# How the expert tiles' rows of x are fetched and turned: two gathers of whole rows and TensorE in place of eight gathers of quarter rows and VectorE

### What is the reference?

```python
def _moe2_ref(x, modality_id, w_gate, modality_bias, w1, w2):    # x: (4608, 512), 8 experts, F = 1024
    logits = x @ w_gate + modality_bias[modality_id]
    e_idx = np.argmax(logits, axis=1)
    ...
    for e in range(E):
        mask = e_idx == e
        h = np.maximum(x[mask] @ w1[e], 0.0)
        out[mask] = gate_w[mask, None] * (h @ w2[e])

def reference(**kwargs):
    attn_out = _attn_ref(...)                                     # pooled attention, (8, 8, 576, 64)
    x = attn_out.transpose(0, 2, 1, 3).reshape(4608, 512)
    x = ((x @ w1) * (x @ w2)) @ w3 @ w_out
    return _moe2_ref(x, ...)
```

### What does the change do?

The rows of tiles 2 and later are gathered as those of tiles 0 and 1: two indirect DMAs of 128 whole rows into `xg`. TensorE transposes them with `turn_x`, called in `mul_y` of the tile before, after f = 4 of the second half; ScalarE and VectorE then split them out of PSUM (`hi_xt`, `lo_xt`). The table of quarter indices (`iq`, with its round trip through `acc_rows`) and VectorE's `turn_rows` and `lo_turned` are gone.

```diff
@@ -564,15 +552,6 @@
             store_meta(B)
 
 
-            sp.wait_ge(rows_ready, 1)
-            sp.dma_start(acc_rows, acc[:, :]).then_inc(acc_out, 16)
-            sp.wait_ge(acc_out, 16)
-            for half in range(2):
-                sp.wait_ge(gathered[2 + half], 16)
-            for i in range(QUARTERS):
-                sp.dma_start(iq[Q * i:Q * (i + 1), :, :],
-                             acc_rows.rearrange("(g t) e -> t g e", t=Q)).then_inc(iq_in, 16)
-
             sp.wait_ge(runs_ready, 1)
             with sp.Fori(1, TILES) as t:
                 new = sp.value_load(new_i[0:1, bass.ds(t, 1)], min_val=0, max_val=1)
...
@@ -727,32 +706,20 @@
             bring_meta(1)
 
 
-            pool.wait_ge(acc_added, STAGES)
-            for i in range(QUARTERS):
-                pool.memset(q_row[Q * i:Q * (i + 1), :], float(i)).then_inc(iq_made, 1)
-            pool.wait_ge(rows_ready, 1)
-            pool.wait_ge(iq_in, 16 * QUARTERS)
-            pool.wait_ge(iq_made, QUARTERS)
-            pool.tensor_scalar(iq[:, :, :], iq[:, :, :], float(QUARTERS), q_row[:, 0:1], ALU.mult,
-                               ALU.add).then_inc(iq_made, 1)
-
             def gather(t, r):
 
                 pool.wait_ge(xg_turned, t - 1)
                 pool.wait_ge(meta_copied, t - 1)
                 col = pool.value_load(col_i[0:1, bass.ds(t, 1)], min_val=0, max_val=EK - 2)
-                pool.wait_ge(iq_made, QUARTERS + 1)
                 pool.wait_ge(rows_ready, 1)
-                pool.tensor_copy(idx_c[:, 2 * r:2 * r + 2], acc[:, bass.ds(col, 2)])
-                pool.tensor_copy(idx_q[:, r, :, :], iq[:, :, bass.ds(col, 2)]).then_inc(idx_copied, 1)
+                pool.tensor_copy(idx_c[:, 2 * r:2 * r + 2], acc[:, bass.ds(col, 2)]).then_inc(idx_copied, 1)
                 pool.wait_ge(rows_ready, 1)
                 pool.wait_ge(idx_copied, t)
-                for g in range(W // Q):
-                    half, n = g // QUARTERS, g % QUARTERS
+                for n in range(2 * r, 2 * r + 2):
                     pool.indirect_dma_start(
-                        out=xq[:, r, g, :], out_offset=None, in_=x_quarters,
-                        in_offset=bass.IndirectOffsetOnAxis(ap=idx_q[:, r, n, half:half + 1], axis=0)).then_inc(
-                            quarters_in[r], 16)
+                        out=xg[:, n, :], out_offset=None, in_=x_rows,
+                        in_offset=bass.IndirectOffsetOnAxis(ap=idx_c[:, n:n + 1], axis=0)).then_inc(
+                            gathered[n], 16)
                 bring_meta(r)
 
             def scatter(t, r):
...
@@ -771,7 +738,8 @@
                 scatter(t, r)
                 if more:
 
-                    pool.wait_ge(quarters_in[r], 16 * (W // Q) * (s + 1))
+                    for n in range(2 * r, 2 * r + 2):
+                        pool.wait_ge(gathered[n], 16 * (s + 2))
                     pool.wait_ge(meta_in[r], 32 * (s + 2))
 
             pool.wait_ge(index_ready, 1)
...
@@ -943,12 +911,12 @@
                 pe.matmul(route_bank(b)[:, TB:TB + EK], ohr[:, g % 2, :], ohc[:, g % 2, :], start=(g == 0),
                           stop=(g == G - 1)).then_inc(tabled, 1)
 
-            def turn_x(t):
+            def turn_x(r, uses):
 
                 pe.wait_ge(ident_made, 1)
                 for half, bank in enumerate(xt_banks):
-                    pe.wait_ge(gathered[2 * t + half], 16)
-                    rows = xg[:, 2 * t + half, :].rearrange("p (k c) -> p c k", c=KC)
+                    pe.wait_ge(gathered[2 * r + half], 16 * uses)
+                    rows = xg[:, 2 * r + half, :].rearrange("p (k c) -> p c k", c=KC)
                     for n in range(KC):
                         mm = pe.transpose(bank[:, n, :], rows[:, n, :], ident[:, :])
                 mm.then_inc(xg_turned, 1)
...
@@ -982,7 +950,7 @@
                     for at in TABLE_AT.get(n, ()) if b else ():
                         table(b - 1, at)
                     if b == B and n == 6:
-                        turn_x(0)
+                        turn_x(0, 1)
 
             def mul_h(t, runs, between=None):
 
...
@@ -1028,7 +996,12 @@
             def step(t, r, s, more):
                 runs = pe.value_load(run_i[0:1, bass.ds(t, 1)], min_val=1, max_val=E)
                 mul_h(t, runs)
-                mul_y(t, runs)
+
+                def turn_next(half, f):
+                    if half and f == 4:
+                        turn_x(1 - r, s + 1 + r)
+
+                mul_y(t, runs, turn_next if more else None)
 
 
             def after_h(f):
...
@@ -1045,7 +1018,7 @@
 
             def after_y(half, f):
                 if half and f == 4:
-                    turn_x(1)
+                    turn_x(1, 1)
 
             mul_h(0, 1, after_h)
             mul_y(0, 1, after_y)
...
@@ -1366,12 +1339,6 @@
                     act.activation(xth[:, :, P * half:P * half + P], bank[:, :, :],
                                    ACT.Copy).then_inc(xth_ready, 1)
 
-            def hi_turned(t):
-                act.wait_ge(xg_turned, t + 1)
-                for n in range(2):
-                    act.activation(xth[:, 2 * n:2 * n + 2, :], xt[:, 2 * n:2 * n + 2, :],
-                                   ACT.Copy).then_inc(xth_ready, 1)
-
             def hi_piece(runs, c):
 
                 act.wait_ge(stage_in[c], 16 * runs)
...
@@ -1409,11 +1376,9 @@
             def step(t, r, s, more):
                 hi_ht(t)
                 if more:
+                    hi_xt(t + 1)
                     if isinstance(t, int) and t == 0:
-                        hi_xt(1)
                         act.wait_ge(runs_ready, 1)
-                    else:
-                        hi_turned(t + 1)
                     new = act.value_load(new_i[0:1, bass.ds(t + 1, 1)], min_val=0, max_val=1)
                     runs = act.value_load(run_i[0:1, bass.ds(t + 1, 1)], min_val=1, max_val=E)
                     with act.If(new > 0):
...
@@ -1706,23 +1671,6 @@
                 cols = slice(2 * r, 2 * r + 2)
                 dve.tensor_copy(gate_c[:, cols], xm[:, r, :, 0])
                 dve.tensor_copy(tok_c[:, cols], xm[:, r, :, 1].bitcast(U32)).then_inc(meta_copied, 1)
-
-            def turn_rows(t, r, rounds):
-                rows = xq[:, r, :, :].rearrange("p g (k c) -> p c g k", c=KC)
-                dve.wait_ge(quarters_in[r], 16 * (W // Q) * rounds)
-                dve.wait_ge(xtl_ready, 2 * t)
-                for n in range(KC):
-                    ins = dve.transpose(xt[:, n, :].rearrange("p (g t) -> p g t", t=Q),
-                                        rows[:, n, :, :])
-                ins.then_inc(xg_turned, 1)
-
-            def lo_turned(t, r, rounds, stored):
-                for n in range(2):
-                    dve.wait_ge(xth_ready, 2 * t + n + 1)
-                    cs = slice(2 * n, 2 * n + 2)
-                    dve.tensor_tensor(xtl[:, cs, :], xt[:, cs, :], xth[:, cs, :].bitcast(F32),
-                                      ALU.subtract).then_inc(xtl_ready, 1)
-                take_meta(r, rounds + 1, stored)
 
             def first_position():
                 lo_x(0, 4)
...
@@ -1984,7 +1932,8 @@
 
             def next_lo(t, r, s):
                 if not (isinstance(t, int) and t == 0):
-                    lo_turned(t + 1, 1 - r, s + r, t)
+                    lo_xt(t + 1)
+                    take_meta(1 - r, s + r + 1, t)
                 new = dve.value_load(new_i[0:1, bass.ds(t + 1, 1)], min_val=0, max_val=1)
                 runs = dve.value_load(run_i[0:1, bass.ds(t + 1, 1)], min_val=1, max_val=E)
                 with dve.If(new > 0):
...
@@ -2004,7 +1953,6 @@
             def step(t, r, s, more):
                 lo_ht(t)
                 if more:
-                    turn_rows(t + 1, 1 - r, s + r)
                     next_lo(t, r, s)
                 gate_y(t, r)
 
```

More of the change, by code:

```diff
@@ L66 @@
 HALF = N // 2
-QUARTERS = DM // P
 XW = DM + E
@@ L93, in build @@
     x_rows = nc.dram_tensor("x_rows", (N + 1, DM), F32).ap()
-    x_quarters = x_rows.rearrange("n (a c) -> (n a) c", a=QUARTERS)
     meta_rows = nc.dram_tensor("meta_rows", (N + 1, 2), F32).ap()
-    acc_rows = nc.dram_tensor("acc_rows", (P, EK), F32).ap()
     v_rows = nc.dram_tensor("v_rows", (B, P, H * HB // 4 * D), F32).ap()
@@ L212, in build @@
         xtl = at("xtl", 80 * KB + Q, [P, KC, W], F32R)
[L214 to L218, removed]
         stage = at("stage", 131 * KB, [P, 4, 2048], F32)
@@ L358, in build @@
         xg_turned = sem("xg_turned")
[L359 to L362, removed]
         meta_in = [sem(f"meta_in{n}") for n in range(2)]
```

### What does the profiler show before the change?

The page is one execution under the profiler, slowest core; times in us unless marked ns, Lnnn a source line. Parts: engine busy times, 40 slices in busy tenths (PEclk is TensorE's granted clock), DMA queues, the critical chain, the costliest instruction groups (busy, mean ns, idle before and its releaser), DMA issues.

```text
span 1294.5 us, 29767 instructions
## 1 busy us (share of the span) xinstructions
PE 1192.0 (92%) x11982; PEld 1098.4 (85%) x11983; DVE 674.9 (52%) x1260; ACT 399.4 (31%) x906; POOL 555.3 (43%) x565
## 2 busy tenths in 40 slices
PE   9989999999999999999999978897888898878887
PEld 7879999999999999999999966677777787767776
DVE  1998988988987665344545822223222432233222
ACT  1666555556555333332323301111111311111111
POOL 2446767766774555000001064443333354433333
PEclk9999999999999999999999987889889898898898
DMA  9836536437443343443446224110111011110011
GB/s 351 298 102 183 150 111 197 131 116 208 111 139 94 103 115 114 135 143 127 134 136 225 66 74 163 41 35 32 32 34 39 24 42 39 35 32 32 32 41 41
DMA packets 103779, 137.88 MB, mean 107 GB/s; under 512 B 20083, under 2 KB 70003, under 8 KB 103668
## 3 DMA queue, kind: packets, MB, share of 16 engines
q1 hardware_dynamic: 41060, 79.51, 19.4%
q10 hardware_dynamic: 53040, 36.29, 9.6%
q0 software_dynamic: 9568, 20.51, 4.9%
HBM read 93.58 MB, written 43.21 MB: 106 GB/s over the span
## 4 chain that ended last, share of the span: by engine, by line
PE 46%; another core or an unknown queue 10%; issue 3%; DVE 1%; ACT 1%; POOL 0%; DMA 0%; ACTq 0%; POOLq 0%; DVEq 0%
PE rt L787 6%; PE rt L788 6%; PE rt L789 6%; PE x2p L787 5%; PE ab L789 5%; PE x2p L789 5%; PE x2p L788 5%; PE ab L788 5%; PE ab L787 5%; DVE htl L1980 1%; ACT hth L1406 1%; PE ab L943 0%; DMA out<-y_out,tok_c 0%; DVE gl L1545 0%
## 5 line engine op out<-in xcount | busy, mean ns | idle before, releaser
L1980 DVE SCALAR_TENSOR_TENSOR htl<-ab,hth 128x512 fp32r<-128x512 f32 x76 | 52.3, 691 | 292.2 <-ACT hth L1406 222.7
L788 PE MATMUL ab<-xtl,e1h 128*128 128x256 f32 x608 | 171.6, 282 | 4.3 <-issue 4.3
L789 PE MATMUL ab<-xth,e1l 128*128 128x256 f32 x608 | 170.2, 280 | 4.2 <-issue 4.2
L787 PE MATMUL ab<-xth,e1h 128*128 128x256 f32 x608 | 170.5, 280 | 3.0 <-issue 2.8
L1406 ACT ACTIVATE hth<-ab 128x512 fp32r<-128x512 f32 x76 | 45.3, 598 | 414.3 <-PE ab L789 229.8
L752 POOL DMA_INDIRECT xq<-x_rows,idx_q x152 | 145.1, 955 | 55.9 <-issue 42.9
L763 POOL DMA_INDIRECT out<-y_out,tok_c x38 | 38.5, 1014 | 243.6 <-DVE y_out L2001 240.0
L787 PE MATMUL x2p<-e2h,hth 128*128 128x512 f32 x152 | 70.7, 465 | 64.1 <-DVE htl L1980 59.2
L787 PEld LDWEIGHTS ab<-xth,e1h 128*128 128x128 f32 x608 | 114.8, 189 | 5.6 <-issue 4.9
L788 PEld LDWEIGHTS ab<-xtl,e1h 128*128 128x128 f32 x608 | 115.1, 189 | 5.2 <-issue 4.5
L789 PEld LDWEIGHTS ab<-xth,e1l 128*128 128x128 f32 x608 | 115.0, 189 | 3.3 <-issue 3.3
(11 more groups left out here) (236 smaller groups left out, 3528.3 us busy)
## 6 DMA issues: line engine op xcount, KB each, us to landing
gr<-g_rows SPq DMA_DIRECT2D x36, 512.0 KB, 3.5
kv<-in_v SPq DMA_DIRECT2D x24, 512.0 KB, 4.7
qt<-in_q ACTq DMA_DIRECT2D x38, 256.0 KB, 4.3
kv<-in_k SPq DMA_DIRECT2D x16, 576.0 KB, 5.3
g_rows<-gst ACTq DMA_DIRECT2D x72, 128.0 KB, 2.8
g_rows<-gst ACTq DMA_DIRECT2D x36, 256.0 KB, 3.2
x_rows<-xr SPq DMA_DIRECT2D x36, 256.0 KB, 2.2
stage<-in_moe_w SPq DMA_DIRECT2D x8, 1024.0 KB
```

What stands on the lines that cost most here:

```text
L787: pe.matmul(outp, lh, rh, start=first, stop=False)
L788: pe.matmul(outp, lh, rl, start=False, stop=False)
L789: return pe.matmul(outp, ll, rh, start=False, stop=last)
L1980: dve.scalar_tensor_tensor(out=htl[:, fs, :].rearrange("p f n -> p (f n)"), in0=ab[n // 2][:, n % 2, :], scalar=0.0, in1=hth[:, fs, :].rea ...
```

### What were the times without the change?

| | |
|---|---|
| time, median of 3 runs (range) | 1159.4 us (1157.26 to 1160.21) |
| profiled execution, span (the page has no other time of it) | 1294.5 us |
| mean granted TensorE clock | 0.953 of full |
| TensorE matmul busy | 1192.0 us (92%) |
| VectorE busy | 674.9 us (52%) |
| ScalarE busy | 399.4 us (31%) |
| GpSimd busy | 555.3 us (43%) |

### What was expected?

The prediction took the timed kernel to be bound by TensorE matmuls without gaps. It added 19.8 us for eighteen turns and 3 us at the change of experts to 1159.4 us, giving 1182 us, range 1169 to 1191.

### Did it help?

The kernel now needs 2.8% more time.

The changed kernel takes 1192.1 us (median of 4 runs, 1188.7 to 1192.7) against 1159.6 us before: 32.5 us more, ratio 1.0283 with a 95% interval of 1.0264 to 1.0301. The forecast was 1182 us with a range of 1169 to 1191.

A forecast was written before the change was run, and what follows sets the result against it.

The forecast's parts named there:

- TensorE has no gaps in timed runs: Expert part: 18 tiles of 22.2 us plus some 4 us of tail make 1156 us, against 1159.4 measured.
- a product of the profiler: TensorE's trace waits for the last low part of h, up to 5.2 us a tile, taken as absent from timed runs.
- eight transposes cost 0.96 us: TensorE, around tile 1's transposes: two starts lie 1.42 us apart that would lie 0.46 us apart without them.
- the work removed from GpSimd and VectorE is worth nothing: Six gathers a tile, VectorE's transposes and the index table were called hidden in the timed run.
- The rival, that timed runs have half of the waits: Half of TensorE's 59 us wait for h goes: 30 us off, 23 added, about 1145 us; chance of faster 0.13.
- `mul_h` starts 0.14 us late: Split just misses the end of mul_y: mul_h starts 0.37 us after the last matmul instead of 0.23.
- About 3 us at the change of experts: At the one change of experts, splitting new weights starts behind the late split of x: 3 us of idling.
- eighteen turns at 1.10 us are 19.8 us: Added TensorE time over eighteen turns, each with 0.96 us of transposes and 0.14 us of late mul_h start.

### Why the forecast had the direction and missed the size

The forecast was 1182 us (1169 to 1191), and 1192.1 us were measured: slower, as forecast, but by 32.5 us and not by 23.

The main cause of the 32.5 us is TensorE's own time: 144 transposes on an engine that in timed runs has no gap. Eight transposes a tile that nobody waits for, added to the old kernel, cost 17.3 us. Another 14.5 us come from where the turn stands, 9 matmuls before the end of `mul_y`: with it moved ahead of the whole second half the kernel took 1177.6 us instead of 1192.1.

The sum against an undisturbed trace of the old schedule (the old kernel with six of eight gathers left out, in which the time is the same and a tile takes 22.14 us):

| term | from the starts of TensorE's instructions | us |
|---|---|---|
| transposes | 23.14 us a tile with the turn moved ahead, less 22.14; 18 times | 18.0 |
| late start of mul_h | 0.37 less 0.23 us in 8 tiles, 0.48 less 0.23 in 8 | 3.1 |
| slower mul_h | 11.31 less 11.24 us in 8 tiles, 11.61 less 11.24 in 8 | 3.5 |
| change of experts, one tile | start 4.20 less 0.23 us; mul_h 13.62 less 11.24 | 6.4 |
| end | 8.1 less 5.4 us after the last matmul's start | 2.7 |
| sum | | 33.7 |

The times differ by 32.5 us, or by 33.4 if the 13 later runs of the old kernel are taken. The two profiled spans differ by 35.7 us (1190.6 less 1154.9), of which 2.0 us lie before tile 1 starts (752.97 against 750.97 us), where the sum doesn't look; among the undisturbed profiles this start varies from 750.97 to 753.72 us.

Point by point:

- That TensorE has no gaps in timed runs, and the waits of the trace are no part of them: right. The old kernel's trace had TensorE waiting 59 us for the low part of h. The 13 later runs of the same kernel have spans of 1155.2 to 1161.1 us at a granted clock of 0.995 to 0.998, against 1294.5 us and 0.953 in that trace. With six of eight gathers left out the time didn't move (1158.3 against 1158.7 us), and the old kernel with all eight gathers and idle transposes added was profiled with no such wait at all. But "a product of the profiler" was too simple: that profile, with the same gathers, was undisturbed (span 1174.9 us, time 1176.7). What disturbed the one execution isn't settled. The Trainium skill, in "NOTIFIC — the notification-queue block", section "3. Interfaces", says that the block through which trace records pass can push back on its producers when a queue or an internal buffer is full, and that this can stall an engine. No run here shows whether it did.
- That eight transposes cost 0.96 us and hide nowhere: right, 0.96 us by the idle transposes (17.3 us in 18), 1.00 by the tile's length (23.14 us less 22.14).
- That the work removed from GpSimd and VectorE is worth nothing: right as far as tested. Six gathers a tile gave no time back. VectorE's turning of x was not taken out by itself, but in the undisturbed trace of the old schedule TensorE waits for nothing from 750 us on.
- The rival, that timed runs have half of the waits, was put at about 1145 us. Its 30 us off and 23 us on make 1152 us; the 7 us more, for a slower clock, were not worked out.
- That `mul_h` starts 0.14 us late: half right. Every second tile it is 0.25 us. The gap had been read from one boundary, that of tile 0.
- About 3 us at the change of experts: the start was 4.0 us late, and TensorE's clock fell to half in that pause, which the sum left out. TensorE stood still from 964.87 to 968.68 us; the granted clock fell to half at about 967 us and was full again from about 973.7 us on. Until then the starts of the next `mul_h` lie 0.21 us apart and not 0.12, and it took 2.4 us longer. The windows of the changed kernel (us; busy by engine; granted clock; DMA) show the level:

```profile
962.00:968.00 6.00, 2.87 (x16) 2.14 (x14) 3.30 (x5) 4.89 (x5) 0.00 (x0) 0.91 0.00 0
969.00:970.00 1.00, 1.00 (x6) 1.00 (x6) 1.00 (x1) 1.00 (x2) 0.00 (x0) 0.50 0.00 0
970.00:972.00 2.00, 2.00 (x11) 2.00 (x11) 2.00 (x2) 1.51 (x1) 0.00 (x0) 0.50 0.00 0
...
974.00:980.00 6.00, 6.00 (x54) 6.00 (x53) 3.65 (x5) 1.51 (x3) 2.31 (x4) 1.00 0.03 9
```

Here 0.50 is 1.2 GHz of 2.4. The old `mul_y` hid this splitting, since VectorE had turned x at the start of `mul_y`; now ScalarE takes up the new weights only after the late split of x. VectorE's timeline in that tile, the low parts of x and then of the first weights:

```profile
963.46 1.29 DVE L1663 TENSOR_TENSOR xtl<-sct,xth 128x512 fp32r<-128x512 f32 x2 [9.14 <-ACT xth L1339]
...
966.14 4.49 DVE L1773 TENSOR_TENSOR e1l<-stage,e1h 128x2048 fp32r<-128x2048 f32 x2 [1.24 <-ACT e1h L1345]
```

In the undisturbed trace of the old schedule the same work begins in mid-`mul_y` (939.46 to 950.37 us), and `mul_h` starts on time at 950.37 us:

```profile
944.46 3.72 ACT L1378 ACTIVATE e1h<-stage 128x2048 fp32r<-128x2048 f32 x2 [0.22 <-issue]
...
946.41 4.49 DVE L1825 TENSOR_TENSOR e1l<-stage,e1h 128x2048 fp32r<-128x2048 f32 x2 [1.21 <-ACT e1h L1378]
```

- The end of the kernel stood in no term, and costs 2.7 us. VectorE works in order: `gate_y` of the first half, ready long before, now stands behind the late split of x. Its timeline at the end of the changed kernel:

```profile
1181.52 1.29 DVE L1663 TENSOR_TENSOR xtl<-sct,xth 128x512 fp32r<-128x512 f32 x2 [9.14 <-ACT xth L1339]
...
1184.12 0.75 DVE L1950 TENSOR_SCALAR y_out<-x2p,gate_c 128x512 f32<-128x512 f32 x1 [1.18 <-issue]
1184.79 0.74 DVE L1950 TENSOR_SCALAR y_out<-rt,gate_c 128x512 f32<-128x512 f32 x1
1189.83 0.15 DVE L1985 COPY gate_c<-xm 128x1 f32<-128x1 f32 x1 [4.30 <-DMA out<-y_out,tok_c]
```

Both halves come out together, and the two scatters follow each other on GpSimd:

```profile
1185.77 1.02 POOL L730 DMA_INDIRECT out<-y_out,tok_c  x1 [15.74 <-DVE y_out L1950]
1187.09 1.00 POOL L730 DMA_INDIRECT out<-y_out,tok_c  x1 [0.30 <-issue]
```

In the old schedule the first half's product and its scatter were out before the last matmul started (1149.46 us):

```profile
1145.72 0.75 DVE L2001 TENSOR_SCALAR y_out<-x2p,gate_c 128x512 f32<-128x512 f32 x1 [1.21 <-issue]
...
1147.37 1.01 POOL L763 DMA_INDIRECT out<-y_out,tok_c  x1 [10.95 <-DVE y_out L2001]
```

The split that delays the end serves nobody. The loop prepares a next tile after each of the 19, also after the last: the profile shows 18 added turns, the last at 1179.73 us, and no `mul_h` after it. So one of the 18 turns, about 1 us by the tile's length, and the 2.7 us at the end are paid for rows that no matmul uses. Leaving this turn out was not tried.

So the step that failed is the sum's treatment of the turn's place. The forecast took 0.96 us for eight transposes and 0.14 us for the late start of `mul_h`, "eighteen turns at 1.10 us are 19.8 us", and "3 us of idling" at the change of experts; a slower `mul_h` and the end of the kernel were no terms of it. By the traces, transposes and late starts are 21.1 us, the change of experts is 6.4, the slower `mul_h` 3.5 and the end 2.7. That TensorE's own time sets the price was right; the effects of the turn's late place were sized at 5.5 us (2.5 for the late starts, 3 for the experts) and are about 15.

### What carries over to other kernels?

When an engine without gaps takes over work, its price is the distance between its starts times the number of calls, and that the relieved engines had slack gives nothing back. Then follow what the moved work holds back on in-order engines: place it early enough that the splits, the rare branches (a new expert) and the last tile behind it stay hidden; here that was worth 14.5 us for one changed line. And before reading gains from a trace, set its span beside the timed runs: with 1294.5 against 1159.4 us, the largest wait of the trace was worth nothing.

### What did the runs show of the hardware?

- `mul_h` has two paces. Its 96 matmuls took 11.24 us where it followed `mul_y` without a pause, 11.31 us after a start of 0.37 us, but 11.61 us (0.121 us a matmul, evenly) after one of 0.48 us, with a granted clock of 1.00 in both (848 to 858 us and 872 to 882 us). With two transposes in place of eight, a start of about 0.48 us was mostly followed by 11.35 us. With the turn moved ahead, the one start after 0.82 us was followed by 11.61 us, again at a clock of 1.00 (962 to 972 us). So the pause goes with it but doesn't decide it alone; the cause is open.
- A transpose of 128x128 fp32 lasts 284 ns (median of 144), but eight in a row delay the next matmuls by only 0.96 to 1.00 us, 0.12 us each: the duration can't be multiplied. The Trainium skill, "TensorE: Matmul & The Clock Gate", section "PE-mode transpose", gives about 275 ns for one of bf16 inside a kernel, and the 284 ns of fp32 here are close to it. Between matmuls, the granted clock stayed 1.00 through the turn (867.40 to 868.30 us).
